# Second attention tile scaled by VectorE instead of GpSimd, and finished on TensorE ahead of the third tile's transposes

### Which function is being tuned?

```python
scores = scale * np.matmul(q_c, k_c.transpose(0, 1, 2, 4, 3))     # per chunk of 64
scores = scores - np.max(scores, axis=-1, keepdims=True)
attn = np.exp(scores)
attn = attn / (np.sum(attn, axis=-1, keepdims=True) + 1e-09)
x = np.matmul(attn, v_c)                                          # as 2304 x 512
...
h = x @ w_in;  g = h - np.tanh(h);  x = g @ w_out                 # 512 -> 2048 -> 512
h = x @ w_in2; g = h * np.tanh(softplus(h)); out = g @ w_out2     # 512 -> 2048 -> 512
```

### What does the change do?

The scaling of tile 1 moves from GpSimd to VectorE, inside `normalise(1)`, where tiles 2 and later already had it. On GpSimd the two parts of the load of weight chunk 2 are then issued without a scaling between them. On ScalarE `keep_first_x_hi(1)` comes before `copy_turned(2)`. On TensorE `turn(2)` comes after `values(1)`. The counts of the semaphores are moved to match.

```diff
@@ buffers
-        row_inv_first = sb("row_inv_first", [P, 2, 2, 4])
+        row_inv_first = sb("row_inv_first", [P, 1, 2, 4])
@@ gpsimd
             scale_first(0)
-            load_in(2)
-            scale_first(1)
-            load_out(2)
+            load_chunk(2)
             load_chunk(3)
@@ scalar
             copy_turned(1)
+            keep_first_x_hi(1)
             copy_turned(2)
-            keep_first_x_hi(1)
             keep_first_x_hi(2)
@@ vector, normalise(t)
-                return 3 * t - min(t, 2)
+                return 3 * t - min(t, 1)
...
-                if t < 2:
+                if t == 0:
                     dve.reciprocal(row_inv_first[:, t, :, :], row_sum_eps[:, :, :]).then_inc(first_inv_ready, 1)
                     return
@@ vector, turn_blocks(t)
-                dve.wait_ge(probs_ready, t - 1)
+                dve.wait_ge(probs_ready, t)
@@ tensor, turn(t)
-                if t < 2:
-                    pe.wait_ge(first_probs_ready, t + 1)
+                if t == 0:
+                    pe.wait_ge(first_probs_ready, 1)
                 else:
-                    pe.wait_ge(probs_ready, t - 1)
+                    pe.wait_ge(probs_ready, t)
@@ tensor, the opening
             turn(1)
-            turn(2)
             wait_for_values(1)
             values(1)
+            turn(2)
             wait_for_values(2)
             values(2)
```

### What did one profiled run look like?

The page is one execution under the profiler, slowest core; times in us unless marked ns, Lnnn a source line. Parts: engine busy times, 40 slices in busy tenths (PEclk is TensorE's granted clock), DMA queues, the critical chain, the costliest instruction groups (busy, mean ns, idle before and its releaser), DMA issues.

```text
span 785.6 us, 13120 instructions
## 1 busy us (share of the span) xinstructions
PE 778.3 (99%) x5132; PEld 724.6 (92%) x5132; DVE 482.7 (61%) x689; ACT 375.1 (48%) x607; POOL 210.0 (27%) x271
## 2 busy tenths in 40 slices
PE   7999999999999999999999999999999999999998
PEld 6999999988888888888888999999999999999998
DVE  6776655564455554445542687886466886465874
ACT  4544434443343333333332687544577544567533
POOL 2421254402323143303440354202332202341000
PEclk9999999999999999999999999999999999999999
DMA  8653266532543343312363746896424896423683
GB/s 269 206 183 90 99 195 200 197 111 105 173 162 115 111 162 116 116 54 81 137 225 121 261 161 210 331 410 269 154 78 151 297 408 254 140 82 108 216 278 122
DMA packets 50956, 140.58 MB, mean 179 GB/s; under 512 B 7504, under 2 KB 15440, under 8 KB 50896
## 3 DMA queue, kind: packets, MB, share of 16 engines
q1 hardware_dynamic: 39648, 96.75, 35.6%
q0 software_dynamic: 11104, 42.74, 15.7%
q10 hardware_dynamic: 144, 0.26, 0.1%
HBM read 99.88 MB, written 35.91 MB: 173 GB/s over the span
## 4 chain that ended last, share of the span: by engine, by line
PE 98%; DVE 1%; DMA 0%; ACT 0%; issue 0%; DVEq 0%
PE psum L1247 8%; PE psum L1249 8%; PE psum L1248 8%; PE psum L1234 8%; PE psum L1236 8%; PE psum L1235 8%; PE psum L1382 7%; PE psum L1344 7%; PE psum L1345 7%; PE psum L1384 7%; PE psum L1346 7%; PE psum L1383 7%; PE psum L1191 1%; PE psum L1157 1%; PE psum L1223 1%; PE psum L1224 1%
## 5 line engine op out<-in xcount | busy, mean ns | idle before, releaser
L930 DVE TENSOR_TENSOR pool_words<-psum,pool_words 128x512 f32<-128x512 f32 (+1 forms) x80 | 50.5, 632 | 112.5 <-ACT pool_words L663 112.5
L1249 PE MATMUL psum<-g_hi,w_lo 128*128 128x512 f32 (+1 forms) x320 | 117.5, 367 | 0.0
L1247 PE MATMUL psum<-g_hi,w_hi 128*128 128x512 f32 (+1 forms) x320 | 117.5, 367 | 0.0
L1248 PE MATMUL psum<-g_lo,w_hi 128*128 128x512 f32 (+1 forms) x320 | 117.5, 367 | 0.0
L1234 PE MATMUL psum<-x_hi,w_hi 128*128 128x512 f32 (+1 forms) x300 | 111.9, 373 | 0.0
L1236 PE MATMUL psum<-x_hi,w_lo 128*128 128x512 f32 (+1 forms) x300 | 110.2, 367 | 0.0
L1235 PE MATMUL psum<-x_lo,w_hi 128*128 128x512 f32 (+1 forms) x300 | 110.2, 367 | 0.0
L663 ACT ACTIVATE pool_words<-psum 128x512 f32<-128x512 f32 (+1 forms) x80 | 44.3, 553 | 134.3 <-PE psum L1236 126.4
L1344 PE MATMUL psum<-w_hi 128*128 128x384 f32 x288 | 96.4, 335 | 0.0
L1346 PE MATMUL psum<-w_hi,w_lo 128*128 128x384 f32 x288 | 96.2, 334 | 0.0
L1345 PE MATMUL psum<-w_lo,w_hi 128*128 128x384 f32 x288 | 96.2, 334 | 0.0
(11 more groups left out here) (152 smaller groups left out, 1569.1 us busy)
## 6 DMA issues: line engine op xcount, KB each, us to landing
w_hi<-s_hi SPq DMA_DIRECT2D x42, 512.0 KB, 5.8
w_lo<-s_lo SPq DMA_DIRECT2D x42, 512.0 KB, 7.5
w_hi<-t_hi SPq DMA_DIRECT2D x18, 384.0 KB, 6.4
w_lo<-t_lo SPq DMA_DIRECT2D x18, 384.0 KB, 8.2
w_hi_words<-w SPq DMA_DIRECT2D x11, 512.0 KB, 3.4
w_lo_words<-w SPq DMA_DIRECT2D x11, 512.0 KB, 3.6
pool_words<-qT SPq DMA_DIRECT2D x18, 256.0 KB, 4.1
pool_words<-v SPq DMA_DIRECT2D x18, 256.0 KB, 4.0
```

Source lines behind the costliest of these rows:

```text
L1247: pe.matmul(ps, w_hi[:, 1, cols], g_hi[:, s, here], start=f == 0, stop=False)
L1248: pe.matmul(ps, w_hi[:, 1, cols], g_lo[:, s, here], start=False, stop=False)
L1249: mm = pe.matmul(ps, w_lo[:, 1, cols], g_hi[:, s, here], start=False, stop=f == FT - 1)
```

### What were the times without the change?

| | |
|---|---|
| median of 3 runs | 787.52 us (787.46 to 787.79) |
| profiled execution: time, span | 787.42 us, 785.6 us |
| busy: PE, DVE, ACT, POOL | 778.3 us (99%), 482.7 (61%), 375.1 (48%), 210.0 (27%) |
| chain of waits, share of PE | 98% |
| start of the first matmul of `hidden(0, 0)` (L1223) | 17.84 us |
| granted TensorE clock, 1.5 to 140 us | 1.00 of full speed in every stretch read |

### What happened to the run time?

About level: a run takes 0.16% more time than it did.

| | before | after |
|---|---|---|
| median | 787.84 us (787.40 to 788.99, 12 executions) | 788.85 us (788.10 to 791.46, 12 executions) |
| ratio after / before | | 1.0016, 95% interval 1.0009 to 1.0023 (the quotient of the two medians is 1.0013) |
| span of the profiled execution | 785.6 us | 787.1 us |
| first scores matmul, first hidden matmul | 4.47, 17.84 us | 5.11, 19.34 us |
| between the two, below called the opening | 13.37 us | 14.23 us |

The kernel is slower by about 1 us. The profiled executions differ by 1.5 us in span and by 1.50 us in the start of the first hidden matmul (19.34 - 17.84), so the whole difference lies ahead of that matmul. Of it, 0.64 us is the later landing of the first load, which differs from one execution to the next (4.41 to 5.11 us in all traces, before and after alike). The opening, which leaves that out, is 0.86 us longer.

A forecast was written before the change was run, and what follows sets the result against it. TensorE was taken to bound nearly the whole span, so the end moves with the first hidden matmul, put at 18.8 us instead of 17.84; the sum of +0.95 us gave 788.45 us, range 787.7 to 789.2.

The forecast's parts named there:

- the order on TensorE: Third tile's transposes wait for the second tile's values on TensorE and start at 15.95 us, 0.95 later than before.
- ScalarE's order: On ScalarE, the second high part holds it until about 16.65 to 16.7 us, which may add 0.05 us.
- The scaling on VectorE: Second tile's scaling leaves GpSimd: its transposes gain 0.1 us at most; third scaling ends near 15.3 us, at no cost.
- The links: Opening's chain: second values 15.3, third transposes 15.95, then 0.69 + 0.65 + 0.76 + 0.74 to first hidden matmul at 18.8 us.
- Nothing downstream took it up: After the first hidden matmul: nothing idles that could take up the added 0.95 us.
- a loss of TensorE's clock: Two new TensorE gaps of about 0.7 us cost some clock, 789.5 us or more; slower had chance 0.11.
- The way to a gain: Earlier second tile and weight chunk 2 shorten the start by 0.3 us, transposes stop queueing: 787.2 us; faster had 0.04.

### Why was the prediction right?

The forecast was 788.45 us with a range of 787.7 to 789.2 and "same" as the likeliest case (0.85); measured were 788.85 us and a ratio of 1.0016. In undisturbed executions, those with a mean granted TensorE clock of at least 0.999, the kernel is 0.89 us above before (788.69 for 787.80), against 0.95 forecast.

**The main cause is the order on TensorE.** The third tile's transposes now queue behind the second tile's values, and those wait for ScalarE's copy of the second tile's transposes. The third tile's transposes came 11.39 us after the first scores matmul, for 10.53 before. The opening, from the first scores matmul to the first hidden matmul, became 14.23 us for 13.37. With the two orders alone, and the scaling left on GpSimd, it was 14.36 us and the undisturbed time 788.69 us, the same as with the whole change. With ScalarE's order alone taken back the time stayed (788.79), so that TensorE's order is what is left.

**The scaling on VectorE** was said to bring 0.1 us at most for the second tile and to put the third scaling back by some 0.36 us at no cost. Both held, the first to 0.03 us: the second tile's gain is 0.13 us of opening. The third scaling ended 10.83 us after the first scores (15.94 - 5.11; forecast 15.3 - 4.47 = 10.83) and TensorE took it up at 11.39. Under the old order the same delay is in the chain: with the scaling alone the opening was 13.74 us, 0.37 longer than before.

**The links**, counted from the first scores matmul: second values 10.76 us (forecast 10.83), third transposes 11.39 (11.48), third values 12.73 (12.82), first hidden matmul 14.23 (14.32). The sum was high by 0.09 us, 0.07 of which is there by the second values already.

**Nothing downstream took it up.** The spans differ by 1.5 us and so do the starts of the first hidden matmul. Of these, 0.64 is the landing of the first load and 0.86 the change.

**What was put aside as unlikely** was a loss of TensorE's clock: new gaps of about 0.7 us would cost it some of its clock and make 789.5 us or more; all slower outcomes together had a chance of 0.11. It is no rarity: 7 of 23 executions of the changed kernel ran 790.6 to 792.5 us at a mean clock of 0.993 to 0.996. But it isn't new either: 29 of 89 executions of the kernel before ran at 0.996 to 0.998. The change left the frequency as it was and made the loss dearer, 2.2 us for 0.95. In the one trace of the changed kernel with the loss, TensorE was at half clock for 6.8 us, in which the second and third tile's values and the third tile's transposes followed one another; the opening was 15.56 us. Why the loss is cheaper before isn't shown, as no trace of the kernel before caught one. Its mean clock, mostly 0.998 against 0.996, points to about half the time at half clock (an estimate: 0.002 of 786 us, doubled, is some 3 us). Over all executions, those with lost clock in, the means are 789.4 and 788.1 us, so that the change costs 1.3 us on average and 0.9 undisturbed. The median stayed inside the range because fewer than half of the executions lose clock. The argument against the loss, that a longer gap before had left the clock at full speed, was drawn from a single execution, which couldn't show it.

**The way to a gain**, an earlier second tile and an earlier load of the third weight chunk, was said to lead to 787.2 us and gave nothing beyond the 0.13 us. The second part of the load of the third chunk and the load of the fourth were issued up to 2.3 us earlier (the last at 12.97 for 15.23 us), and TensorE had waited for no weights before.

What stays open is what takes the clock. In three profiled executions with the new order it fell at 15.3 to 15.8 us, after a gap of 1.66 us before the first values: twice inside the next gap, of 0.69 us, and once 0.2 us behind it. Neither gap alone is shown to do it. With the first gap filled none of 11 executions lost clock, and with the two later ones filled 2 of 11 did. The kernel before with its first gap made larger lost clock in one of 11 only. Without the additions of 1e-9 the kernel before kept its clock in its profile after the same 1.66 us, with a next gap of 0.22 us, and in all of 11 executions.

### What carries over to other kernels?

Finishing one tile before the next is started makes a chain out of two, if a stage goes back and forth between two engines: here it cost 0.9 us to let the second tile's values go ahead of transposes that were ready 0.56 us before TensorE came to them. Move work to the engine whose chain isn't the one that ends last: VectorE set the end of the opening, so adding a scaling of 0.69 us to it, with the old orders, lost 0.37. Taking the three additions of 1e-9 off it (0.2, 0.2 and 0.6 us; each row sum holds exp(0) = 1, so that float32 keeps it unchanged) in the kernel before gained 0.8 us of opening, and at 787.1 us that kernel beat both others (787.8 and 788.7). A single profiled execution can't show what happens in three of ten; look at the spread of the times and the clock of each.

### What did the runs show of the hardware that was not expected?

**The clock falls after short gaps, in some executions of the same program.** With the changed kernel's gap of 1.66 us before the first values and the next of 0.69 us, TensorE's granted clock went to 0.50 of full speed, 1.2 GHz, for about 6.8 us (15.3 to 22.1 in one trace; as long in the two others). Whether it did went together with when full clock had come first. The program puts fillers (matmuls whose results nothing reads) where TensorE would stand idle. In the execution that lost its clock the eight filler rows after the third scores took 1.16 us, and the gap behind the next fillers was 1.66 us; the undisturbed one of the same program had, in its timeline,

```profile
10.17 1.83 PE L1279 MATMUL psum<-ident 128*128 128x128 f32 x8
...
13.63 0.69 PE L1197 MATMUL psum<-pool_words 64*64 64x64 f32 x32 [0.75 <-ACT pool_words L629]
```

that is, slower fillers and thereby a gap of 0.75 us. The three traces that lost it (the changed kernel run again, with ScalarE's order taken back, and without the additions of 1e-9) had all come to full clock by 9.1 us, where the 32 scores matmuls of the third tile took 0.69 us and not 1.13. The traces with the new order and an undisturbed clock (the changed kernel, the two orders alone, fillers put into the two later gaps) had slower filler rows there, 1.47 to 2.07 us for the eight, except the one whose first gap was filled. That is too few for more than a hint, and the kernel before kept its clock with early full clock and a gap of 1.47 us, and without the additions of 1e-9 with a gap of 1.66 us.

**The clock column doesn't show the slow start.** It reads 1.00 from the first microsecond, while in the profile after the matmuls of the first 10 us take 1.6 to 2 times as long: the 32 scores matmuls at 5.11 us take 1.13 us, and those of a later tile 0.69; four filler rows take 1.22 us at 6.17 and 0.61 at 12.28. Where the column reads 0.50, in the changed kernel's execution with lost clock, 32 values matmuls take 1.13 us for 0.69 as well. The Trainium skill, "TensorE: Matmul & The Clock Gate", Part 1, says that the throttled clock is the default and that activity releases it; the durations agree, 1.13 against 0.69 us, and the column does not.

**GpSimd slows a small VectorE operation beside it.** The addition of 1e-9 on 8 elements per partition took 0.57 us while GpSimd scaled the second tile, and 0.17 us without. In the kernel before:

```profile
12.42 0.17 DVE L895 TENSOR_TENSOR row_sum_eps<-row_sum,eps 128x8 f32<-128x8 f32 x1
...
13.41 0.57 DVE L895 TENSOR_TENSOR row_sum_eps<-row_sum,eps 128x8 f32<-128x8 f32 x1
```

GpSimd was busy from 12.92 to 13.95 us, and the second addition ended about when it did, at 13.98. The Trainium skill, "GPSIMD Engine Reference", section 8, has GpSimd share its SBUF interfaces with VectorE, with contention where VectorE's instruction has two inputs in SBUF. The trace agrees: the reduction before it, with one input, took 0.63 us for its usual 0.67, while the addition took three times its own. With the additions taken out, the third tile's scaling on VectorE (two inputs in SBUF) started at 13.76 us, while GpSimd's ran until 14.06, and took 0.85 us for 0.69.
